# Cross terms of split fp32 products as bf16 matmuls on the upper halves of fp32r operands

**Profile.** One profiled execution on the slowest core, in us unless ns is written; L12 is line 12 of the kernel. 1 busy time (PEld: TensorE's weight loads), 2 busy tenths in 40 slices (PEclk: granted clock), 3 DMA queues, 4 the chain that ended last, 5 costly groups with the idle time before them and its releaser, 6 DMA issues.

```text
span 2370.5 us, 37152 instructions
## 1 busy us (share of the span) xinstructions
PE 2324.2 (98%) x15003; PEld 1916.1 (81%) x15003; DVE 1042.0 (44%) x2051; ACT 696.6 (29%) x1317; POOL 1265.8 (53%) x1193
## 2 busy tenths in 40 slices
PE   6899999999989999999999999999999999999999
PEld 4778888887778888888888888888888888888887
DVE  5977777774333343233333333333333432323232
ACT  4555555554311111111121111111211223222222
POOL 6777566662255554454555455554545575434432
PEclk9999999999999999999999999999999999999999
DMA  3134333332431221121132112112211310000001
GB/s 109 55 113 128 117 114 118 107 112 86 153 102 49 85 79 50 32 85 49 49 83 72 59 50 85 49 55 79 84 49 49 101 31 16 19 14 14 14 23 58
DMA packets 127930, 165.79 MB, mean 70 GB/s; under 512 B 6864, under 2 KB 72848, under 8 KB 127760
## 3 DMA queue, kind: packets, MB, share of 16 engines
q1 hardware_dynamic: 127760, 163.42, 22.8%
HBM read 126.07 MB, written 37.32 MB: 69 GB/s over the span
## 4 chain that ended last, share of the span: by engine, by line
PE 74%; DMA 1%; DVE 0%; ACT 0%; SPq 0%; issue 0%; ACTq 0%
PE bank L1450 41%; PE bank L1435 31%; PE bank L212 2%; DMA h_early<-h_out 1%; PE bank L1372 0%; PE bank L1457 0%; PE bank L1364 0%; DMA route_dram<-x_sum 0%; ACT h_out L222 0%; SPq L1242 0%; ACT L1511 0%; DVE route L1643 0%; DVE colsum L1638 0%; DVE route L1631 0%; DVE rowsum L1625 0%
## 5 line engine op out<-in xcount | busy, mean ns | idle before, releaser
L1325 POOL TENSOR_TENSOR h_hl<-h_out,h_hl 128x512 fp32r<-128x512 f32 x480 | 616.6, 1291 | 815.8 <-ACT h_hl L1531 815.8
L1450 PE MATMUL bank<-h_hl,w_hl 128*128 128x512 f32 x4320 | 993.8, 389 | 0.4 <-issue 0.4
L1450 PEld LDWEIGHTS bank<-h_hl,w_hl 128*128 128x128 f32 x4320 | 810.7, 188 | 169.1 <-issue 0.7
L1531 ACT CAST h_hl<-h_out 128x512 fp32r<-128x512 f32 x480 | 296.2, 620 | 1078.1 <-DVE h_out L1592 1059.4
L1435 PE MATMUL bank<-x_early,w_hl 128*128 128x512 f32 x1764 | 409.4, 390 | 6.3 <-ACT h_out L222 6.3
L1435 PEld LDWEIGHTS bank<-x_early,w_hl 128*128 128x128 f32 x1764 | 332.2, 188 | 75.8 <-issue 6.7
L1592 DVE SCALAR_TENSOR_TENSOR h_out<-bank,w_raw 128x512 f32<-128x512 f32 x260 | 179.9, 692 | 374.5 <-PE bank L1435 367.5
L1435 PE MATMUL bank<-x_late,w_hl 128*128 128x512 f32 x1440 | 332.9, 389 | 0.0
L1435 PEld LDWEIGHTS bank<-x_late,w_hl 128*128 128x128 f32 x1440 | 270.3, 188 | 56.1
L1613 DVE TENSOR_TENSOR x_sum<-x_sum,bank 128x512 f32<-128x512 f32 x216 | 146.9, 686 | 348.9 <-PE bank L1450 348.9
L212 PE MATMUL bank<-x_early,w_hl 128*128 128x512 f32 x1116 | 298.5, 406 | 0.0
(11 more groups left out here) (125 smaller groups left out, 1880.5 us busy)
## 6 DMA issues: line engine op xcount, KB each, us to landing
w_raw<-in_moe_w SPq DMA_DIRECT2D x50, 768.0 KB, 5.2
h_early<-h_out SPq DMA_DIRECT2D x124, 256.0 KB, 2.5
h_raw<-h_early SPq DMA_DIRECT2D x31, 1024.0 KB, 5.5
w_raw<-route_dram SPq DMA_DIRECT2D x96, 256.0 KB, 4.9
kq_t<-in_kq_rows SPq DMA_DIRECT2D x48, 256.0 KB, 2.8
kv<-in_kv_cols SPq DMA_DIRECT2D x24, 384.0 KB, 3.6
w_raw<-in_moe_w_in SPq DMA_DIRECT2D x4, 768.0 KB, 4.8
w_raw<-in_moe_w_out SPq DMA_DIRECT2D x4, 768.0 KB, 4.4
```

Source lines behind the costliest of these rows:

```text
L1325: pool.tensor_tensor(h_hl[:, s % 2, 1, f, :], gated[:, n % 2, :], h_hl[:, s % 2, 0, f, :].bitcast(F32), ALU.subtract).then_inc(pool_lo, 1)
L1450: m = pe.matmul(bank[:, 4 + kc, :], w2_hl[hn % 2][:, a, f, kc * P:(kc + 1) * P], h_hl[:, s % 2, c, f, :], start=n + f == 0, stop=n == len( ...
L1531: act.copy(h_hl[:, s % 2, 0, f, :], gated[:, n % 2, :]).then_inc(act_h, 1)
```

**Timings so far.**

| | before |
|---|---|
| median of 3 runs | 2371.44 us |
| span of the profiled execution | 2370.5 us |
| TensorE matmul busy | 2324.2 us (98%), 15,003 instructions |
| TensorE weight load busy | 1916.1 us (81%) |
| VectorE / ScalarE / GpSimd busy | 1042.0 / 696.6 / 1265.8 us |
| chain that ended last | TensorE 74%; L1450 41%, L1435 31% |

**Reference program.**

```python
# attention, per batch and head, 768 steps, head_dim 48
y[t]  = q[t] @ state
state = state + beta[t] * outer(k_n[t], v[t] - k_n[t] @ state)
# experts: x is [3072, 384], w1[e] [384, 1024], w2[e] [1024, 384], P from 8 Sinkhorn rounds
for e in range(8):
    out += P[:, e:e+1] * (np.maximum(x @ w1[e], 0.0) @ w2[e])
# feed-forward: w_in [384, 2048], w_out [2048, 384]
h = x @ w_in
g = h * (1.0 / (1.0 + np.exp(-1.702 * h)))
return g @ w_out
```

**Modification.** Only the low parts change type, from fp32r to bf16. The product high x high stays fp32r. The two cross terms become bf16 matmuls; the high operand of each is read in place, as the upper two bytes of every four-byte element, with a step of two bf16 elements. The order of the three products stays. The buffers `w1_hl`, `x_early`, `x_late`, `h_hl`, `w2_hl` and `gate_hl` are taken apart into a high and a low buffer each.

```diff
-PARTS = ((0, 0), (0, 1), (1, 0))
+PARTS = 3
+def upper(t):
+    halves = t.bitcast(BF16)
+    return bass.AP(halves.tensor, halves.offset + 1, [*halves.ap[:-1], [2, halves.ap[-1][1] // 2]])
+
+def part(n, w_hi, w_lo, x_hi, x_lo):
+    return ((w_hi, x_hi), (upper(w_hi), x_lo), (w_lo, upper(x_hi)))[n]
...
-        h_hl = sb("h_hl", [P, 2, 2, FC, TB], F32R)
-        w2_hl = [sb(f"w2_hl{n}", [P, 2, FC, DM], F32R) for n in range(2)]
+        h_hi = sb("h_hi", [P, 2, FC, TB], F32R)
+        h_lo = sb("h_lo", [P, 2, FC, TB], BF16)
+        w2_hi = [sb(f"w2_hi{n}", [P, FC, DM], F32R) for n in range(2)]
+        w2_lo = [sb(f"w2_lo{n}", [P, FC, DM], BF16) for n in range(2)]
...
-                        pool.tensor_tensor(h_hl[:, s % 2, 1, f, :], gated[:, n % 2, :],
-                                           h_hl[:, s % 2, 0, f, :].bitcast(F32), ALU.subtract).then_inc(pool_lo, 1)
+                        pool.tensor_tensor(h_lo[:, s % 2, f, :], gated[:, n % 2, :],
+                                           h_hi[:, s % 2, f, :].bitcast(F32), ALU.subtract).then_inc(pool_lo, 1)
...
                         for f in range(FC):
-                            for n, (a, c) in enumerate(PARTS):
-                                m = pe.matmul(bank[:, 4 + kc, :], w2_hl[hn % 2][:, a, f, kc * P:(kc + 1) * P],
-                                              h_hl[:, s % 2, c, f, :], start=n + f == 0,
-                                              stop=n == len(PARTS) - 1 and f == FC - 1)
+                            for n in range(PARTS):
+                                w, g_in = part(n, w2_hi[hn % 2][:, f, at_m], w2_lo[hn % 2][:, f, at_m],
+                                               h_hi[:, s % 2, f, :], h_lo[:, s % 2, f, :])
+                                m = pe.matmul(bank[:, 4 + kc, :], w, g_in, start=n + f == 0,
+                                              stop=n == PARTS - 1 and f == FC - 1)
                         m.then_inc(pe_m2, 1)
```

More of the change, by code:

```diff
@@ L150, in build @@
         x_last = sb("x_last", [P, NT - ET, DM])
-        w1_hl = [sb(f"w1_hl{n}", [P, 2, KC, FH], F32R) for n in range(2)]
-        x_early = sb("x_early", [P, 2, KC, EARLY_TOK], F32R)
+        w1_hi = [sb(f"w1_hi{n}", [P, KC, FH], F32R) for n in range(2)]
+        w1_lo = [sb(f"w1_lo{n}", [P, KC, FH], BF16) for n in range(2)]
+        x_early = sb("x_early", [P, KC, EARLY_TOK], F32R)
+        x_early_lo = sb("x_early_lo", [P, KC, EARLY_TOK], BF16)
         w_raw = sb("w_raw", [P, 2, KC * FH])
@@ L157, in build @@
         gate_raw = sb("gate_raw", [P, KC, E])
-        gate_hl = sb("gate_hl", [P, 2, KC, E], F32R)
+        gate_hi = sb("gate_hi", [P, KC, E], F32R)
+        gate_lo = sb("gate_lo", [P, KC, E], BF16)
         rowsum = sb("rowsum", [P, NT])
@@ L210, in early_products @@
             for m in parts:
[L211 to L215, removed]
+                kc, n_part = m // PARTS, m % PARTS
+                at_f, at_t = slice(f * P, (f + 1) * P), slice(blk * TB, (blk + 1) * TB)
+                w, x_in = part(n_part, w1_hi[i % 2][:, kc, at_f], w1_lo[i % 2][:, kc, at_f],
+                               x_early[:, kc, at_t], x_early_lo[:, kc, at_t])
+                last = pe.matmul(bank[:, b, 0:TB], w, x_in, start=m == 0, stop=m == KC * PARTS - 1)
+            if KC * PARTS - 1 in parts:
                 last.then_inc(pe_e, 1)
@@ L260, in early_w1_high @@
             wait(act, pe_e, PASS_FIRST[i - 1] if i > 0 else 0)
-            act.copy(w1_hl[i % 2][:, 0, kc, :], w1_raw[i % 2][:, kc, :]).then_inc(act_w1e, 1)
+            act.copy(w1_hi[i % 2][:, kc, :], w1_raw[i % 2][:, kc, :]).then_inc(act_w1e, 1)
         def early_w1_low(pool, i, kc):
             pool.wait_ge(act_w1e, KC * i + kc + 1)
-            pool.tensor_tensor(w1_hl[i % 2][:, 1, kc, :], w1_raw[i % 2][:, kc, :],
-                               w1_hl[i % 2][:, 0, kc, :].bitcast(F32), ALU.subtract).then_inc(pool_w1e, 1)
+            pool.tensor_tensor(w1_lo[i % 2][:, kc, :], w1_raw[i % 2][:, kc, :],
+                               w1_hi[i % 2][:, kc, :].bitcast(F32), ALU.subtract).then_inc(pool_w1e, 1)
         with ExitStack() as at:
@@ L306, in build @@
             BT, BE, BC = 0, 4, 6
-            PRODUCTS = KC * len(PARTS)
+            PRODUCTS = KC * PARTS
             LOW = 4096.0
@@ L536, in logit_products @@
                         pe.wait_ge(dve_gate, 2)
-                        for n, (a, c) in enumerate(PARTS):
+                        at_t = slice(b * TB, (b + 1) * TB)
+                        for n in range(PARTS):
                             for kc in range(KC):
-                                m = pe.matmul(bank[0:E, to, 0:TB], gate_hl[:, a, kc, :],
-                                              x_early[:, c, kc, b * TB:(b + 1) * TB], start=n + kc == 0,
-                                              stop=n == len(PARTS) - 1 and kc == KC - 1)
+                                w, x_in = part(n, gate_hi[:, kc, :], gate_lo[:, kc, :],
+                                               x_early[:, kc, at_t], x_early_lo[:, kc, at_t])
+                                m = pe.matmul(bank[0:E, to, 0:TB], w, x_in, start=n + kc == 0,
+                                              stop=n == PARTS - 1 and kc == KC - 1)
                         m.then_inc(pe_lt, 1)
@@ L698, in turned @@
                         act.wait_ge(pe_t, t + 1)
-                        act.copy(x_early[:, 0, :, t * P:(t + 1) * P],
+                        act.copy(x_early[:, :, t * P:(t + 1) * P],
                                  bank[:, b, 0:DM].rearrange("p (k t) -> p k t", k=KC)).then_inc(act_t, 1)
@@ L896, in turned_low @@
                         dve.wait_ge(act_t, t + 1)
-                        dve.tensor_tensor(x_early[:, 1, :, at], bank[:, b, 0:DM].rearrange("p (k t) -> p k t", k=KC),
-                                          x_early[:, 0, :, at].bitcast(F32), ALU.subtract).then_inc(dve_t, 1)
+                        dve.tensor_tensor(x_early_lo[:, :, at], bank[:, b, 0:DM].rearrange("p (k t) -> p k t", k=KC),
+                                          x_early[:, :, at].bitcast(F32), ALU.subtract).then_inc(dve_t, 1)
                     def logits_out(b, at):
@@ L907, in gate_split @@
                         dve.wait_ge(ld_gate, 16)
-                        dve.tensor_copy(gate_hl[:, 0, :, :], gate_raw[:, :, :]).then_inc(dve_gate, 1)
+                        dve.tensor_copy(gate_hi[:, :, :], gate_raw[:, :, :]).then_inc(dve_gate, 1)
                         dve.wait_ge(dve_gate, 1)
-                        dve.tensor_tensor(gate_hl[:, 1, :, :], gate_raw[:, :, :], gate_hl[:, 0, :, :].bitcast(F32),
+                        dve.tensor_tensor(gate_lo[:, :, :], gate_raw[:, :, :], gate_hi[:, :, :].bitcast(F32),
                                           ALU.subtract).then_inc(dve_gate, 1)
@@ L1129, in _ @@
                         body(p)
-        x_late = sb("x_late", [P, 2, KC, TOK - EARLY_TOK], F32R)
-        h_hl = sb("h_hl", [P, 2, 2, FC, TB], F32R)
-        w2_hl = [sb(f"w2_hl{n}", [P, 2, FC, DM], F32R) for n in range(2)]
+        x_late = sb("x_late", [P, KC, TOK - EARLY_TOK], F32R)
+        x_late_lo = sb("x_late_lo", [P, KC, TOK - EARLY_TOK], BF16)
+        h_hi = sb("h_hi", [P, 2, FC, TB], F32R)
+        h_lo = sb("h_lo", [P, 2, FC, TB], BF16)
+        w2_hi = [sb(f"w2_hi{n}", [P, FC, DM], F32R) for n in range(2)]
+        w2_lo = [sb(f"w2_lo{n}", [P, FC, DM], BF16) for n in range(2)]
         x_sum = sb("x_sum", [P, KC, EARLY_TOK])
@@ L1153, in x_block @@
         def x_block(c, kc, b):
+            early, late = ((x_early, x_late), (x_early_lo, x_late_lo))[c]
             if b < NB - 2:
-                return x_early[:, c, kc, b * TB:(b + 1) * TB]
-            return x_late[:, c, kc, b * TB - EARLY_TOK:(b + 1) * TB - EARLY_TOK]
+                return early[:, kc, b * TB:(b + 1) * TB]
+            return late[:, kc, b * TB - EARLY_TOK:(b + 1) * TB - EARLY_TOK]
         def x_tile(c, t):
-            return x_late[:, c, :, (t - ET) * P:(t - ET + 1) * P]
+            return (x_late, x_late_lo)[c][:, :, (t - ET) * P:(t - ET + 1) * P]
         def sums(b):
@@ L1293, in high, with low @@
                     _, k, f = raw.shape
-                    pool.tensor_tensor(dst[:, 0, :, :], raw[:, :, :], ones[:, 0:1].unsqueeze(2).to_broadcast(
+                    pool.tensor_tensor(dst[:, :, :], raw[:, :, :], ones[:, 0:1].unsqueeze(2).to_broadcast(
                         [P, k, f]), ALU.mult).then_inc(pool_whi, 1)
-                def low(dst, raw, n):
+                def low(dst, hi, raw, n):
                     pool.wait_ge(pool_whi, n + 1)
-                    pool.tensor_tensor(dst[:, 1, :, :], raw[:, :, :], dst[:, 0, :, :].bitcast(F32),
+                    pool.tensor_tensor(dst[:, :, :], raw[:, :, :], hi[:, :, :].bitcast(F32),
                                        ALU.subtract).then_inc(pool_w, 1)
@@ L1307, in high1 @@
                         pool.wait_ge(pe_m1, FC * ups_before(hn - 1))
```

(34 more changed lines are left out.)

**Predicted.** The prediction took TensorE as the bound: 115 us for leaving fp32r less 35 us gained by bf16 products made 80 us longer, so 2450 us was expected, with a range from 2318 to 2570.

**Outcome.** New time over old: 1.0084, so slower.

| | before | after |
|---|---|---|
| median | 2370.93 us (4 runs beside it) | 2391.3 us (4 runs, 2390.07 to 2392.22) |
| ratio | | 1.0084, 95% interval 1.007 to 1.0099 |
| span of the profiled execution | 2370.5 us | 2390.3 us |
| weight load busy | 1916.1 us (81%) | 1188.2 us (50%) |
| last VectorE step of the attention (yp) | 561.8 us | 552.7 us |

The change makes the kernel 0.8% slower, some 20 us. It gives 7.8 us back before the main loop begins and loses 27.6 us in it. TensorE is still the bound: VectorE, ScalarE and GpSimd are as busy as before.

The account below looks back on a forecast made before the run.

Parts of the forecast that it names:

- TensorE bounds the kernel: Where the change acts, TensorE is busy throughout at full clock, one product every 0.2257 us; nothing else is near the bound.
- the 16-bit load behind fp32r is not fetched ahead: On an attention line, the load after fp32r products began 0.27 us after the previous load ended, with its own product.
- the place in the attention schedule: Rival: the attention line's gap is not from types, bf16 loads stay hidden, near 2321 us; chance of faster 0.32.
- Its price: Going from fp32r to bf16 once per triple, 2,880 times at about 0.04 us, costs 115 us.
- the 50.5 us of idle time: Idle time before weight loads on the 16-bit attention line, against 1.5 us on a line with f32 weights.
- The gain of the bf16 products: 5,760 products turned to bf16 give back at most 12 ns each, 70 us together; 35 us taken.
- The sum: Whole kernel: 115 us lost to type changes less 35 us gained, 80 us longer; chance of slower by over 0.2% 0.61.

Follow-up runs that it names:

- the two kernels ordered by type: The changed kernel with all fp32r products first inside every accumulation, 2356.8 us; the same with every second accumulation run backwards, 2343.8 us.

**Why the prediction had the direction right and the size wrong.**

The main cause of the measured outcome: TensorE changes from fp32r to bf16 once in every three products (a way out of fp32r), and the 16-bit weight load behind an fp32r product is not fetched ahead. The trace after has some 2,850 such loads, with 0.27 us of idle time of the load path before each on average, and the same products ordered by type, with 846 of them, took 2356.8 us instead of 2391.3. Against this loss the gain was small, since a bf16 product whose moving operand is read with a four-byte step runs no faster than fp32r: with packed operands in both bf16 products (the low parts taken twice) and as many ways out, the kernel took 2356.4 us. Either of the two mended alone makes it faster than before the change.

Per triple of products, in the main loop: before 3 x 226.6 = 679.8 ns, after 691.0. Three runs give the parts: both bf16 products on packed operands 678.0 ns, both with strided weights 680.3, both with strided moving operands 699.6. A packed product takes 215.6 ns, by the load starts in a stretch of bf16 products. So after the change there are 226.6 for the fp32r product, 215.6 + 1.2 for the bf16 product with strided weights, 215.6 + 10.8 = 226.4 for the one with a strided moving operand, and the rest, 691.0 - 669.8 = 21.2 ns, is charged to the way out. The gain is 10.0 ns and the loss 21.2. With the paces of the kernel in which all products are bf16, 215.0 and 226.3 ns, they are 11.9 and 23.1.

Point by point:

- That TensorE bounds the kernel and nothing else comes into it was right: a second ScalarE pass over every hidden value (263 us more busy time) left the time within 4 us of a forecast that counted TensorE alone.
- That the 16-bit load behind fp32r is not fetched ahead, read from a small f16 line behind large products in the attention, was right and was the mechanism. That it belongs to the types and not to the place in the attention schedule is now shown: it appears behind fp32r in the main loop, and on that attention line, which mostly has a bf16 product in front of it now, such gaps fell from 66 to 13. The reading itself was generous: of the 50.5 us of idle time that the prediction held against this line only 18.7 ended by "issue", the rest by other engines.
- Its price was the term that failed: 40 ns each and 115 us in all were forecast, and it measured 21 to 23 ns, 60 to 67 us. The 40 ns were the small rest of a stretch of 1.93 us read to 10 ns, after taking off a first product whose share was itself an estimate. Such a difference can be wrong by as much as it amounts to.
- The gain of the bf16 products was forecast as 35 us. By the runs it is 2,880 x 10.0 to 11.9 ns, 29 to 34 us: nearly right, and from the reason that the prediction gave as a guess, that half of the products read an operand with a four-byte step. The step matters in the moving operand (10.8 ns), hardly in the weights (1.2 ns).
- Not counted at all: the attention, in which large products that are computed early stand between small 16-bit ones. Its last VectorE step came 9 us earlier (552.7 for 561.8 us), and the main loop began 7.8 us earlier, though by the triples above it should have begun later. With all large products in bf16 that step came at 542.8 us, 19 us earlier, of which the 810 large products before it, at 4.4 ns each, make 3.6: so by this comparison the fp32r stretches between 16-bit products cost some 15 us beyond their own pace. That the missing ways out behind them are the reason is argued and not shown: with only one bf16 product in three, 56 of the 66 gaps stayed on the attention line, yet the step came 3.0 us earlier, with triples longer than before.
- The sum: 2,508 x 11.2 = 28 us longer in the main loop, 8 us shorter before it, 20 us in all. The forecast was 80: the price of the way out makes 48 to 55 us of the difference, the attention most of the rest.

On the two paces, the Trainium skill bears: "TensorE: Matmul & The Clock Gate", section "Wait — 56ns, not 53.3ns?", gives 215.7 ns from start to start for 512 columns at full clock. The 215.0 to 215.6 ns of bf16 products with packed moving operands agree; it names no type, and fp32r here took 226.6. "SBUF — State Buffer", in its note on cachelines under "Door 1: The DMA port swizzle", says that at least two accesses to a 16-byte line keep full bandwidth. Strided bf16 makes four to a line and still took 10 to 11 ns more per product, so that rule does not hold for the moving operand of these products.

**What to carry to other kernels.**

Count the changes of type on TensorE before mixing fp32r and bf16: behind an fp32r product the 16-bit weight load was not fetched ahead (some 21 to 25 ns each, and fp32r products some 3 ns slower beside it), so products should be put in order by type, over as many as the banks allow. A high part read in place as the upper half of a four-byte element was nearly free as weights and cost all of that product's gain as moving operand; a packed copy by an engine with time to spare gives it back. Done together, these made a change that lost 0.8% into one that gained 2.5% (2312.3 against 2371.4 us).

**What the runs showed of the hardware that was not expected.**

- A 512-column fp32r product took 226.6 ns at full granted clock, a bf16 one with a packed moving operand 215.0 to 215.6, and a bf16 one whose moving operand has a four-byte step 225.5 to 226.3, the same as fp32r. The weight loads were hidden in all three.
- The way out of fp32r is asymmetric in the records: fp32r loads behind bf16 products are fetched ahead, 16-bit loads behind 512-column fp32r products were not (in the main loop of the changed kernel all 2,500 and more have the gap). Every way out comes with a way back, so the runs price the pair; that all of it falls on the way out is read from the trace and not separated by a run.
- The loss of mixing is not only in the ways out. With 0.043 of them a triple, in the kernel ordered by type over whole units, the fp32r products still stood 229.6 ns apart, 226.8 in the kernel before. So a price that grows with the number of fp32r products before a way out (21 ns behind one, 25 behind two, 29 between the two kernels ordered by type) need not be a price of the way out; how much is the slower products, and what slows them, stays open.
